# Gates, value sum and inner-row copies of a fused retention and two-MoE kernel in free PSUM banks, with second-phase normalising and smaller GpSimd pieces

**Profiler page.** The page is one execution under the profiler, slowest core; times in us unless marked ns, Lnnn a source line. Parts: engine busy times, 40 slices in busy tenths (PEclk is TensorE's granted clock), DMA queues, the critical chain, the costliest instruction groups (busy, mean ns, idle before and its releaser), DMA issues.

```text
span 875.5 us, 14875 instructions
## 1 busy us (share of the span) xinstructions
PE 802.6 (92%) x5053; PEld 701.1 (80%) x5053; DVE 553.2 (63%) x804; ACT 421.6 (48%) x813; POOL 448.1 (51%) x378
## 2 busy tenths in 40 slices
PE   7989899988999999788999988978899999999995
PEld 6868788886679998566999966747688888888884
DVE  2589799997757888763788633353354555455453
ACT  3465655543436555343665423543355455455453
POOL 3478788886528889652888522147121121121121
PEclk9999999999999999999999999989999999999998
DMA  8982122122111242211124012306545555555553
GB/s 310 312 267 87 49 97 73 50 83 73 48 37 49 73 144 85 68 53 37 49 73 144 25 49 56 123 5 115 152 155 169 165 168 167 169 167 166 174 163 104
DMA packets 48362, 99.66 MB, mean 114 GB/s; under 512 B 7489, under 2 KB 8643, under 8 KB 48294
## 3 DMA queue, kind: packets, MB, share of 16 engines
q1 hardware_dynamic: 42934, 87.40, 32.1%
q0 software_dynamic: 4944, 10.96, 4.2%
q10 hardware_dynamic: 432, 0.63, 0.2%
HBM read 89.50 MB, written 10.40 MB: 114 GB/s over the span
## 4 chain that ended last, share of the span: by engine, by line
PE 65%; DVE 11%; POOL 8%; issue 7%; ACT 4%; DMA 2%; POOLq 0%; SPq 0%; ACTq 0%; DVEq 0%
PE banks L1447 7%; PE banks L1449 7%; PE banks L1448 7%; DVE hidL L849 5%; PE banks L1645 5%; PE banks L1646 5%; PE banks L1647 5%; PE banks L1503 4%; PE banks L1431 4%; PE banks L1432 4%; PE banks L1433 4%; PE banks L1505 3%; PE banks L1504 3%; POOL AL L509 3%; ACT hidH L1135 2%
## 5 line engine op out<-in xcount | busy, mean ns | idle before, releaser
L1447 PE MATMUL banks<-BH,AH 128*128 128x384 f32 x504 | 172.4, 342 | 12.3 <-DVE g L812 7.1
L1449 PE MATMUL banks<-BH,AL 128*128 128x384 f32 x504 | 169.4, 336 | 0.0
L1448 PE MATMUL banks<-BL,AH 128*128 128x384 f32 x504 | 169.2, 336 | 0.0
L849 DVE TENSOR_TENSOR hidL<-hid,hidH 128x384 fp32r<-128x384 f32 x72 | 76.6, 1065 | 65.4 <-ACT hidH L1135 65.4
L1447 PEld LDWEIGHTS banks<-BH,AH 128*128 128x128 f32 x504 | 95.2, 189 | 20.0 <-DVE g L812 10.3
L1503 PE MATMUL banks<-dH,hidH 128*128 128x512 f32 x216 | 89.4, 414 | 23.6 <-DVE hidL L849 23.3
L509 POOL TENSOR_TENSOR AL<-s_ab,AH 128x1024 fp32r<-128x1024 f32 x36 | 96.1, 2669 | 9.1 <-ACT AH L1113 8.4
L1448 PEld LDWEIGHTS banks<-BL,AH 128*128 128x128 f32 x504 | 95.3, 189 | 0.3
L1449 PEld LDWEIGHTS banks<-BH,AL 128*128 128x128 f32 x504 | 95.0, 189 | 0.0
L521 POOL TENSOR_TENSOR dL<-wraw,dH 128x512 fp32r<-128x512 f32 x36 | 47.0, 1304 | 87.4 <-ACT dH L1128 87.4
L1505 PE MATMUL banks<-dH,hidL 128*128 128x512 f32 x216 | 86.3, 399 | 0.0
(11 more groups left out here) (190 smaller groups left out, 1718.2 us busy)
## 6 DMA issues: line engine op xcount, KB each, us to landing
wraw<-w_moe SPq DMA_DIRECT2D x168, 256.0 KB, 3.1
wraw<-w_moe SPq DMA_DIRECT2D x36, 512.0 KB, 3.6
vr<-v_rows SPq DMA_DIRECT2D x15, 320.0 KB, 4.9
qt<-q_t SPq DMA_DIRECT2D x16, 288.0 KB, 5.2
y_rows<-y_sb SPq DMA_DIRECT2D x6, 768.0 KB, 6.1
kt<-k_t SPq DMA_DIRECT2D x15, 288.0 KB, 4.2
kr<-k_rows SPq DMA_DIRECT2D x16, 256.0 KB, 3.4
mask<-c_mask SPq DMA_DIRECT2D x4, 160.0 KB, 5.4
```

The costliest lines, as they stand in the source:

```text
L849: V.tensor_tensor(hidL[:, a, :], hid[:, n % F1, a * HALF:(a + 1) * HALF], hidH[:, a, :].bitcast(F32), ALU.subtract).then_inc(s_hidL, 1)
L1447: mm(to, wh, bh, start=first and k == 0, stop=False, skip_group_check=True)
L1448: mm(to, wh, bl, start=False, stop=False, skip_group_check=True)
L1449: i = mm(to, wl, bh, start=False, stop=k == 1, skip_group_check=True)
```

**Timings so far.**

| | us |
|---|---|
| median of 3 runs (lowest to highest) | 885.03 (884.99 to 886.29) |
| the profiled execution's own time | 877.32 |
| its span in the profile | 875.5 |
| TensorE busy, matmuls | 802.6 (92%) |
| VectorE busy | 553.2 (63%) |
| ScalarE busy | 421.6 (48%) |
| GpSimd busy | 448.1 (51%) |

**Computes.**

```python
# 1: q, k, v [4, 8, 576, 64]; D[h, i, j] = gamma_h ** (i - j) for i >= j, else 0
ret = ((q @ k.T) / 8 * D) @ v                       # -> x [2304, 512]
# 2: dense layer; w_gate, w_val [512, 1536], w_out [1536, 512]
xn = x / sqrt(mean(x * x, axis=-1) + 1e-6) * rms_g
g = xn @ w_gate
x = (g * sigmoid(g) * (xn @ w_val)) @ w_out         # [2304, 512]
# 3: experts; w1 [8, 512, 1024], w2 [8, 1024, 512]
e = argmax(x @ moe2_w_gate); gate_w = softmax(x @ moe2_w_gate)[e]
out = gate_w * sigmoid((x @ w_output_gate)[:, e]) * (relu(x @ w1[e]) @ w2[e])
```

**Change tried.**

- The two sigmoids are written to PSUM banks 2 and 3 and the value sum to bank 5, which are free while an up stage runs, in place of the SBUF tiles `sig` and `v1`.
- In the down stage ScalarE first copies each half of the inner rows to a PSUM bank (7 and 1), from step 1 on, and VectorE takes `hidL` as that copy minus `hidH`. ScalarE makes the second half's `hidH` before the step's `dH`, where it made it after.
- GpSimd's differences `AL`, `BL` and `dL` go in several instructions (256 columns each for the weights, 384 for the input), with one semaphore increment per group as before. The weight sums of the first two groups go to GpSimd in part.
- Normalising and summing of the next block's input are cut in pieces of 384 columns or less and spread over the down stage, two tasks to a step; nothing of it is left in the first up stage but the root. The inverse root of the second batch is copied to a fifth row of `late`.
- The last results of a block are all taken out of PSUM at the start of the next block.

```diff
@@ -159,15 +159,13 @@
         p_m5 = sb_in(b_stack, "p_m5", [P, 1, HALF])
         g0 = sb_in(b_stack, "g0", [P, 1, HALF])
         g1 = sb_in(b_stack, "g1", [P, 1, HALF])
-        v1 = sb_in(b_stack, "v1", [P, 1, HALF])
-        sig = sb_in(b_stack, "sig", [P, 2, HALF])
         hv = sb_in(b_stack, "hv", [P, 2, HALF])
         route_c = sb_in(b_stack, "route_c", [P, 2, EXPERTS, TILES])
         plan_c = sb_in(b_stack, "plan_c", [1, 3, PLAN, EXPERTS])
         rec = sb_in(b_stack, "rec", [P, TILES, 2], U32)
         h_stack = ExitStack()
         hid = sb_in(h_stack, "hid", [P, F1, BLOCK])
-        late = sb_in(h_stack, "late", [P, 4, SEQ])
+        late = sb_in(h_stack, "late", [P, 5, SEQ])
         h_stack.close()
         y_t = sb_in(b_stack, "y_t", [P, 2, KD, HALF])
         lg_t = sb_in(b_stack, "lg_t", [2 * EXPERTS, 2, HALF])
...
@@ -326,7 +327,10 @@
 
             return blk * 7 - (len(DVE_LOW) if blk > 0 else 0) + b + 1
 
-        DOWN_B = {0: B21, 1: B11, 2: B22, 3: T1, 5: T2, 6: T3, 7: NT4}
+        DOWN_B = {1: B21, 2: B11, 3: B22, 6: T1, 7: T2, 8: T3, 9: NT4}
+        ROWS_FIRST = (2, 3, 0, 1)
+        NORMED = {0: {B21: 4, B11: 4, B22: 8}, 1: {B21: 10, B11: 12, B22: 14}, 2: {B21: 22, B11: 24, B22: 22}}
+        ALL_NORMED = (8, 16, 24)
         N_KV, N_QK = 2 * 16, 2 * 16
         UNITS = BATCH * PAIRS
 
@@ -484,30 +488,35 @@
 
                 pool.wait_ge(s_BH, blk * 7 + (b + 1))
                 src = t3[:] if b == T3 else x_part(blk, b)
-                nc.gpsimd.tensor_tensor(BL[:, b], src, BH[:, b].bitcast(F32), ALU.subtract).then_inc(s_BL, 1)
+                for k in range(2):
+                    i = nc.gpsimd.tensor_tensor(BL[:, b, k], src[:, k], BH[:, b, k].bitcast(F32), ALU.subtract)
+                i.then_inc(s_BL, 1)
 
             def sums_a(n):
 
                 if n >= N1:
                     return
                 r = wraw[:, n % 2, :]
-                pool.wait_ge(s_Sd, 6 + 2 * n)
+                pool.wait_ge(s_Sd, 2 * (n + 1))
                 nc.gpsimd.tensor_tensor(s_ab[:, 1, :], s_ab[:, 0, :], r[:, 0:HK], ALU.subtract).then_inc(s_S, 1)
-                pool.wait_ge(s_S, 2 * (n - 2) + 1)
+                pool.wait_ge(s_S, 2 * n + 1)
                 nc.gpsimd.tensor_tensor(s_ab[:, 3, :], r[:, HK:2 * HK], s_ab[:, 1, :], ALU.subtract).then_inc(s_S, 1)
 
             def low_a(n):
                 if n < N1:
                     pool.wait_ge(s_Ha, n + 1)
-                    src = wraw[:, n % 2, 0:2 * HK].rearrange("p (o n) -> p o n", o=2)
-                    nc.gpsimd.tensor_tensor(AL[:, n % 2, A11:A12 + 1, :], src, AH[:, n % 2, A11:A12 + 1, :].bitcast(F32),
-                                            ALU.subtract).then_inc(s_La, 1)
+                    for o in (A11, A12):
+                        i = nc.gpsimd.tensor_tensor(AL[:, n % 2, o, :], wraw[:, n % 2, o * HK:(o + 1) * HK],
+                                                    AH[:, n % 2, o, :].bitcast(F32), ALU.subtract)
+                    i.then_inc(s_La, 1)
 
             def low_S(n):
                 if n < N1:
                     pool.wait_ge(s_HS, n + 1)
-                    nc.gpsimd.tensor_tensor(AL[:, n % 2, S1:S4 + 1, :], s_ab[:], AH[:, n % 2, S1:S4 + 1, :].bitcast(F32),
-                                            ALU.subtract).then_inc(s_LS, 1)
+                    for o in range(4):
+                        i = nc.gpsimd.tensor_tensor(AL[:, n % 2, S1 + o, :], s_ab[:, o, :],
+                                                    AH[:, n % 2, S1 + o, :].bitcast(F32), ALU.subtract)
+                    i.then_inc(s_LS, 1)
 
             def low_b22(n):
                 if n < N1:
...
@@ -823,17 +833,23 @@
                 V.tensor_tensor(g1[:], x, p_z[:], ALU.add).then_inc(s_g1, 1)
                 dve.wait_ge(s_sig0, n + 1)
                 wait(dve, s_h0, n)
-                V.tensor_tensor(hv[:, 0:1, :], g0[:], sig[:, 0:1, :], ALU.mult).then_inc(s_hv0, 1)
+                V.tensor_tensor(hv[:, 0:1, :], g0[:], banks[:, SIG[0]:SIG[0] + 1, 0:HALF], ALU.mult).then_inc(s_hv0, 1)
                 dve.wait_ge(s_sig1, n + 1)
                 wait(dve, s_h1, n)
-                V.tensor_tensor(hv[:, 1:2, :], g1[:], sig[:, 1:2, :], ALU.mult).then_inc(s_hv1, 1)
+                V.tensor_tensor(hv[:, 1:2, :], g1[:], banks[:, SIG[1]:SIG[1] + 1, 0:HALF], ALU.mult).then_inc(s_hv1, 1)
                 run(between)
                 dve.wait_ge(s_m7, n + 1)
                 dve.wait_ge(s_m5c, n + 1)
-                V.tensor_tensor(v1[:], x, p_m5[:], ALU.add).then_inc(s_v1, 1)
+                if n == 0:
+                    dve.wait_ge(s_sq, UNITS)
+                elif f == 0:
+                    dve.wait_ge(s_y, n // F1 * 2 * TPH)
+                wait(dve, s_h1, n)
+                val = banks[:, VAL:VAL + 1, 0:HALF]
+                V.tensor_tensor(val, x, p_m5[:], ALU.add).then_inc(s_v1, 1)
                 dve.wait_ge(s_v1, n + 1)
                 dve.wait_ge(s_hv1, n + 1)
-                V.tensor_tensor(hid[:, f:f + 1, HALF:BLOCK], hv[:, 1:2, :], v1[:], ALU.mult).then_inc(s_h1, 1)
+                V.tensor_tensor(hid[:, f:f + 1, HALF:BLOCK], hv[:, 1:2, :], val, ALU.mult).then_inc(s_h1, 1)
                 run(then)
                 if f < F1 - 1:
                     first_gate(n + 1)
@@ -846,8 +862,13 @@
 
                 n, a = m // 2, m % 2
                 dve.wait_ge(s_hidH, m + 1)
-                V.tensor_tensor(hidL[:, a, :], hid[:, n % F1, a * HALF:(a + 1) * HALF], hidH[:, a, :].bitcast(F32),
-                                ALU.subtract).then_inc(s_hidL, 1)
+                if n % F1 == 0:
+                    V.tensor_tensor(hidL[:, a, :], hid[:, 0, a * HALF:(a + 1) * HALF], hidH[:, a, :].bitcast(F32),
+                                    ALU.subtract).then_inc(s_hidL, 1)
+                else:
+                    dve.wait_ge(s_hcopy, 2 * (F1 - 1) * (n // F1) + m - 2 * F1 * (n // F1) - 1)
+                    V.tensor_tensor(hidL[:, a, :], banks[:, COPY[a], 0:HALF], hidH[:, a, :].bitcast(F32),
+                                    ALU.subtract).then_inc(s_hidL, 1)
 
             def norm_task(q, k):
                 return lambda: normalise(q, k)
@@ -858,23 +879,34 @@
             def low_task(m):
                 return lambda: low_hidden(m)
 
-            IN_UP = [root_task(2, i) for i in range(3)] + [norm_task(q, k) for q in (2, 3) for k in range(KD)]
-            IN_DOWN = [root_task(3, i) for i in range(3)] + [norm_task(q, k) for q in (4, 5) for k in range(KD)]
-            DOWN_T = {0: T3, 1: T1, 4: T2, 6: NT4}
+            def sum_task(blk, b, k):
+                return lambda: sums_b(blk, b, (k,))
+
+            IN_UP = [root_task(2, i) for i in range(3)]
+            LATE_NORM = [root_task(3, i) for i in range(3)] + [norm_task(4, k) for k in range(KD)]
+
+            def down_tasks(blk):
+
+                parts = (2, 3) if blk == 1 else (5,)
+                tasks = [norm_task(q, k) for q in parts for k in ROWS_FIRST]
+                tasks += [lambda: None] * (2 * 4 - len(tasks))
+                tasks += [sum_task(blk, b, k) for b in (T3, T1, T2, NT4) for k in range(2)]
+                return tasks + (LATE_NORM if blk == 1 else [])
+
             for blk in range(BLOCKS):
                 n0 = blk * F1
                 for f in range(F1):
-                    hidden(n0 + f, [low_task(2 * n0 + 1)] if f == F1 - 1 else (), IN_UP[f:f + 1] if blk == 0 else (),
-                           [low_task(2 * n0)] if f == F1 - 2 else ())
+                    hidden(n0 + f, [low_task(2 * n0 + 1)] if f == F1 - 1 else (),
+                           [low_task(2 * n0)] if f == F1 - 2 else [low_task(2 * n0 + 2)] if f == F1 - 1
+                           else IN_UP[f:f + 1] if blk == 0 else ())
+                tasks = down_tasks(blk + 1) if blk + 1 < BLOCKS else []
                 for f in range(F1):
-                    if f < F1 - 1:
+                    if 0 < f < F1 - 1:
                         low_hidden(2 * (n0 + f + 1))
-                    if blk + 1 < BLOCKS and f in DOWN_T:
-                        sums_b(blk + 1, DOWN_T[f])
+                    run(tasks[2 * f:2 * f + 1])
                     if f < F1 - 1:
                         low_hidden(2 * (n0 + f + 1) + 1)
-                    if blk == 0:
-                        run(IN_DOWN[f:f + 1])
+                    run(tasks[2 * f + 1:2 * f + 2])
 
 
             dve.wait_ge(s_down, BLOCKS * 2 * F1)
...
@@ -1134,6 +1164,19 @@
                 wait(act, s_down, m - 1)
                 S.activation(hidH[:, a, :], hid[:, n % F1, a * HALF:(a + 1) * HALF], ACT.Copy).then_inc(s_hidH, 1)
 
+            def copy_hidden(m):
+
+                n, a = m // 2, m % 2
+                act.wait_ge(s_h1 if a else s_h0, n + 1)
+                if n % F1 == 1:
+                    if a == 0:
+                        act.wait_ge(s_zc, n + F1 - 1)
+                    else:
+                        act.wait_ge(s_h0, n + F1 - 1)
+                else:
```

(93 more changed lines are left out.)

53 lines of the change are left out of this document (13 added, 40 removed).

**Estimate beforehand.** Down stages were taken as bound by a ring of ScalarE, VectorE and TensorE waits, not TensorE alone. From 885 us, minus 21 (ring), minus 3 (ways into down stages), plus 2 (costs) gave 863 us, range 854 to 875.

**Effect.** New time over old: 0.9457, so faster.

The changed kernel took 836.92 us (median of 4 runs, 836.55 to 837.83) beside 885.01 us of the kernel before (884.22 to 886.29): a ratio of 0.9457, 95% interval 0.944 to 0.9473. That is 48 us less, where 22 were forecast and 31 was the most that the range held. Measured again later, on another chip, it took 838.06 us, ratio 0.9454 (0.9431 to 0.9478).

The account below looks back on a forecast made before the run.

Parts of the forecast that it names:

- The chain of waits in the down stage: Down stages: dH, hidH, hidL in turn make TensorE lose about 0.85 us a step; ending this wins 21 us.
- TensorE is full inside the up stages: Up stages: gates and value sum in PSUM speed VectorE up but shorten only the way to the down stage.
- The borders: Way from an up stage to its down stage: shorter by some 1 us in each of three blocks, 3 us.
- The costs that were set against it: Two more ScalarE copies a step (1.0 us) and last results ahead of the next block's copies: minus 2 us.
- The strongest way to the other side: Up stages: fuller ScalarE, shorter pieces make GpSimd slowest; 36 steps lose 0.8 us each, 890 us; slower had chance 0.08.

**Why the prediction was wrong.**

The main cause of the 48 us: VectorE operations with two operands in SBUF waited for GpSimd instructions that read SBUF, and TensorE waited for VectorE. The change put an operand of the commonest ones into PSUM. Done alone on the kernel before, hidL (the low part of the inner rows) from PSUM copies brought 26 us (863.2 us, ratio 0.9712) and gates and value sum in PSUM 10 us (875.8 us, ratio 0.9885); with ScalarE's new order added, the three brought 39 us (847.5 us, ratio 0.9556). In the changed kernel, gates and value sum back in SBUF cost 23 us with GpSimd's short pieces and 8.7 us with its instructions whole.

The durations show the wait directly. In the kernel before, hidL with both operands in SBUF took 0.54 to 0.56 us each time that no GpSimd instruction overlapped it, and 1.42 us on average (up to 2.17) where one did. With one operand in PSUM it took 0.55 to 0.56 us each time.

The Trainium skill's page "SBUF — State Buffer", in the section "Who interferes with whom", says that a VectorE instruction with two SBUF inputs contends with a GpSimd instruction that reads SBUF. Its section "SBUF: two separate sides" adds that whichever of the two began first has the shared ports for the whole instruction. The traces agree: a normalising operation of 8 columns lasted 2.36 us and ended 0.03 us after a GpSimd instruction of 2.58 us that had begun 0.25 us earlier.

- **The chain of waits in the down stage was right.** The forecast was that ScalarE's dH (high part of the weights), its hidH (high part of the inner rows) and VectorE's hidL, one after the other (0.63, 0.51, 1.34 us), made TensorE wait 0.85 us a step, and that the change ends this. A step went from 4.97 to 4.08 us, the waits for hidL from 23.3 to 1.7 us, the three down stages (from their second step on) from 162.7 to 137.7 us: 25 us, where 21 were counted. The forecast took the shorter duration for that of a PSUM operand; hidL from SBUF is as short when GpSimd is not in the way.
- **The step that failed: "TensorE is full inside the up stages".** By it, gates and value sum in PSUM were to bring nothing there, and the three up stages gained 12.2 us (10.3, 1.3 and 0.6). It was read from the second up stage, taken for the first. The first one took 104.6 us for the work that the second did in 88.0, and the change cut it to 94.3. Its steps carried the next block's normalising, 2.75 us each because each ran into GpSimd's 2.58 us instruction, and TensorE waited 7.1 us for VectorE's gate sums. With the gates in PSUM alone, and the normalising still there, that stage took 93.3 us: the faster gate products let the normalising begin before GpSimd's instruction, and it took 0.61 us. Without the normalising and with the old gates it took 97.5 us. So of the 16.6 us that this stage had over the second, the gates alone took 11.3 and leaving the normalising out 7.1; the two gains are not to be added. TensorE was busy for 89% of this stage and VectorE for 92%.
- **The borders were mis-sized.** 1 us was counted for each of the three ways from an up stage to its down stage. The borders (first steps of the down stages) gained 7.2 us (9.9, 11.1 and 8.0 us to 7.7, 7.7 and 6.4).
- **The costs that were set against it did not come.** Two more ScalarE copies a step and the later emptying of PSUM were priced at 2 us; the changed kernel's borders and down stages show no such wait, and ScalarE is busy for 31 of the 46 us of the first down stage.
- **How the miss adds up.** The forecast was 26 us too high. That is 4 us in the down stages, 12.2 in the up stages, 4.2 in the borders, 3.7 before the first up stage, for which nothing was counted, and the 2 us of costs.
- **The strongest way to the other side was half real.** Short GpSimd pieces do make GpSimd slower in an up stage: on the kernel before, alone, they cost 5 us in the second and 5 us in the third. But they cost it only with the gates in SBUF: in the changed kernel the second up stage took 93.0 us with short pieces and 89.3 with whole ones then, and 86.7 and 86.9 us with the gates in PSUM, where the kernel's times are the same too, 836.9 and 836.5 us. GpSimd was also less full than the forecast had it: busy for 84% of the first and second up stage before and 79% of the third, and not over 90%.
- **Several parts cure the same wait, so their gains do not add.** The down stages with their borders took 191.6 us before and 159.5 after. On the kernel before, the PSUM copies alone took 23.5 us off, ScalarE's new order alone 12.6 and short pieces alone 12.0; undoing both the copies and the order in the changed kernel gave back only 12.6.
- **Part of the gain may have come through the clock.** Between 50 and 525 us, stretches of 25 us show TensorE's granted clock below full in six cases before (0.93, 0.95, 0.98, 0.93, 0.93, 0.93, from 50, 75, 100, 175, 200 and 350 us) and in one after (0.93, from 75 us). The shortfalls add to 25 x 0.35 = 8.8 us before and 1.8 us after. As an estimate from these rows, at most 7 of the 48 us came that way; it was not tested by itself, so this part is not shown.

The 3.7 us before the first up stage came with the short pieces: they alone, on the kernel before, made that start 3.5 us earlier, and with whole pieces the changed kernel's start is back at 87.2 us. It was then given back in the first up stage (94.3 against 90.6 us). Why was not looked into.

**What to carry to other kernels.**

Before saying which engine bounds a kind of stage, read every stage of that kind by itself: the first may carry other work. Where VectorE and GpSimd run side by side, look for VectorE operations that take 0.5 us in one place and over 1 us in another; an operand in a free PSUM bank frees both engines, and cutting GpSimd's instructions is the weaker cure (26 and 10 us against 8 us here, each alone). A stand-in experiment that shrinks an operation does not take away what it waits for, so check its duration before believing its result. Here a stand-in of 8 columns still took 2.36 us.

**What the runs showed of the hardware.**

- The duration of a VectorE operation with two SBUF operands can be almost all waiting: 8 columns in 2.36 us, 384 columns in 2.75 us, and the same 384 columns in 0.61 us when it began 0.13 us ahead of GpSimd's instruction.
- It goes both ways: a GpSimd group of 256-column pieces took 1076 ns a piece beside gate products from SBUF and 742 ns beside those from PSUM.
- TensorE's clock fell after a stretch in which TensorE was often idle. In the kernel before, after the second border (TensorE busy for 6.91 of 11.00 us), this stretch shows a mean granted clock of 0.57, most of it at the lower level of 1.2 GHz, and matmuls began 0.43 us apart in place of 0.23:

```profile
357.00:361.00 4.00, 3.83 (x10) 2.56 (x11) 3.76 (x2) 0.73 (x2) 3.35 (x2) 0.57 0.79 261
```

It does not follow each time: without the normalising in the first up stage, TensorE was as idle over the first border (busy for 6.94 of 11.00 us from 185.4 us), and the granted clock stayed at 1.00 there and after.

- In every trace but that of the kernel before, TensorE stands still for 11 to 15 us in the first turn of the experts' loop. In the changed kernel:

```profile
PE banks L1704 <- issue: 12.3, 1, 12.3
```

VectorE and ScalarE stand still too, and GpSimd issues its indirect stores in that time. What holds the others is open and was not tried. It has no part in the 48 us: the time before the experts already differs by that much, and variants of both kernels show it.
